# Attention: where GpSimd makes the low parts of a weight piece

**Profile.** How to read it: one execution, slowest core, us unless ns; L and a number is a source line. 1 busy time by engine, 2 the same in 40 slices (tenths; PEclk the granted TensorE clock), 3 DMA queues, 4 the chain that set the end, 5 groups by cost and what they waited for, 6 DMA issues and landing times.

```text
span 688.3 us, 12491 instructions
## 1 busy us (share of the span) xinstructions
PE 663.3 (96%) x4576; PEld 598.4 (87%) x4577; DVE 450.5 (65%) x1051; ACT 301.9 (44%) x704; POOL 294.0 (43%) x314
## 2 busy tenths in 40 slices
PE   5999999789999999999999999999999999999996
PEld 5777777679999999999889989988998899899885
DVE  3677777737888888759466556646655665566463
ACT  2788887235778776625133123313322331333120
POOL 4788878162221222134242453255235424532515
PEclk9899999889999999999999999999999999999998
DMA  6635506258777776621010110011011101110003
GB/s 209 233 104 190 181 22 204 101 172 259 244 249 252 227 237 219 212 65 31 30 34 29 62 62 31 31 62 62 15 48 62 36 27 61 62 32 1 1 0 138
DMA packets 30089, 73.97 MB, mean 107 GB/s; under 512 B 5584, under 2 KB 5584, under 8 KB 30032
## 3 DMA queue, kind: packets, MB, share of 16 engines
q1 hardware_dynamic: 28128, 66.84, 29.7%
q0 software_dynamic: 1584, 5.15, 2.0%
q10 hardware_dynamic: 320, 1.22, 0.5%
HBM read 65.64 MB, written 7.55 MB: 106 GB/s over the span
## 4 chain that ended last, share of the span: by engine, by line
PE 92%; POOL 2%; DVE 2%; DMA 1%; issue 1%; ACT 1%; SPq 0%; DVEq 0%; ACTq 0%
PE wide L1579 28%; PE bank L1549 17%; PE bank L1428 7%; PE wide L1442 6%; PE wide L1549 6%; PE bank L1365 4%; PE bank L1349 4%; PE wide L1317 3%; PE bank L1430 3%; PE wide L1444 3%; PE bank L1503 2%; PE bank L1332 2%; PE wide L1503 1%; PE bank L1291 1%; DMA stages<-in_moe_w 1%
## 5 line engine op out<-in xcount | busy, mean ns | idle before, releaser
L1269 DVE SCALAR_TENSOR_TENSOR acc<-wide,p,acc 128x512 f32<-128x512 f32 x135 | 101.4, 751 | 72.6 <-PE wide L1579 72.6
L578 POOL TENSOR_TENSOR bias<-cum_bc,cum_col 64x64 f32<-64x64 f32 (+4 forms) x80 | 60.9, 770 | 24.6 <-ACT probs L725 19.7
L653 POOL TENSOR_TENSOR wr1l<-stages,wr1h 128x1024 fp32r<-128x1024 f32 x8 | 19.2, 2400 | 103.4 <-ACT wr1h L802 103.4
L653 POOL TENSOR_TENSOR wr0l<-stages,wr0h 128x1024 fp32r<-128x1024 f32 x7 | 16.8, 2401 | 101.2 <-ACT wr0h L802 101.2
L965 DVE CUSTOM_DVE_ANT_0 bias<-wide,bias 64x64 f32<-64x64 f32 (+4 forms) x80 | 37.2, 485 | 31.6 <-PE wide L1322 20.7
L1579 PE MATMUL wide<-wr0h,hT0l 128*128 128x512 f32 x144 | 56.1, 390 | 0.0
L1579 PE MATMUL wide<-wr0h,hT0h 128*128 128x512 f32 x144 | 56.1, 389 | 0.0
L1579 PE MATMUL wide<-wr1h,hT1h 128*128 128x512 f32 x144 | 56.1, 389 | 0.0
L1579 PE MATMUL wide<-wr1h,hT1l 128*128 128x512 f32 x144 | 56.1, 389 | 0.0
L1579 PE MATMUL wide<-wr0l,hT0h 128*128 128x512 f32 x144 | 56.0, 389 | 0.0
L1579 PE MATMUL wide<-wr1l,hT1h 128*128 128x512 f32 x144 | 56.0, 389 | 0.0
(11 more groups left out here) (305 smaller groups left out, 2113.1 us busy)
## 6 DMA issues: line engine op xcount, KB each, us to landing
stages<-in_moe_w SPq DMA_DIRECT2D x96, 512.0 KB, 4.2
cum_bc<-cum_dram SPq DMA_DIRECT2D x6, 576.0 KB, 8.1
x_rows<-x_slots SPq DMA_DIRECT2D x7, 384.0 KB, 4.1
v_nat<-in_v SPq DMA_DIRECT2D x8, 320.0 KB, 3.0
q_raw<-in_q SPq DMA_DIRECT2D x8, 288.0 KB, 4.1
k_raw<-in_k SPq DMA_DIRECT2D x8, 288.0 KB, 4.7
cum_bc<-cum_dram ACTq DMA_DIRECT2D x2, 576.0 KB, 4.8
x_dram<-x_nat SPq DMA_DIRECT2D x1, 1024.0 KB, 5.7
```

The source lines that it names most:

```text
L578: g.tensor_tensor(bias[u % BIASES][0:R, 0:K], cum_bc[0:R, it % 2 * (4 * S) + (2 * pl + hh) * S:][:, 0:K], cum_col[0:R, i, it * 4 + (2 * pl ...
L653: g.tensor_tensor(wr[r % 2][1][:, W2AT:ROUND_W], stage[slot], wr[r % 2][0][:, W2AT:ROUND_W].bitcast(F32), ALU.subtract).then_inc(m["w2_lo" ...
L1269: ins = ve.scalar_tensor_tensor(out=acc[:, t, :], in0=y, scalar=p_, in1=acc[:, t, :], op0=ALU.mult, op1=ALU.add)
```

**Starting point.**

| | before |
|---|---|
| time, median of 3 runs | 689.32 us (688.4 to 690.61) |
| the profiled execution | 690.2 us, span 688.3 us |
| PE busy, whole span | 663.3 us (96%) |
| DVE / ACT / POOL busy | 450.5 / 301.9 / 294.0 us |
| POOL biases (L578) | 80, mean 770 ns, 60.9 us |
| attention, from the first to the last maximum (L965) | 19.7 to about 123 us |

**Task.**

```python
scores = scale * np.matmul(q, k.transpose(0, 1, 3, 2))
cum = np.cumsum(np.maximum(s, 0.0), axis=-1)
bias = -(cum[:, :, :, None] - cum[:, :, None, :])
scores = np.where(causal, -1000000000.0, scores + np.minimum(bias, 0.0))
attn = np.exp(scores - np.max(scores, axis=-1, keepdims=True))
attn = attn / (np.sum(attn, axis=-1, keepdims=True) + 1e-09)
x = np.matmul(attn, v)
...
h = np.maximum(xe @ w1[e], 0.0)      # expert e of the mixture
ye = h @ w2[e]
```

**Change tried.** The four quarters of a pair's low part leave the four last, largest biases of that pair. The first is made behind the second bias of the next pair, the second behind the fourth, the third and fourth behind the sixth; the last pair's four follow the last sums. Order and shape of the operations are otherwise the same.

```diff
-            def split_first(half, x, quarter):
+            QUARTERS = {1: (0,), 3: (1,), 5: (2, 3)}
+            def split_first(pair, quarter):
+                x = pair % 4
                 if quarter == 0:
-                    pool.wait_ge(m["hi_done"], half * 4 + (x + 1))
+                    pool.wait_ge(m["hi_done"], pair + 1)
                 n = PIECE // 4
-                cols = slice(half * (4 * PIECE) + x * PIECE + quarter * n, half * (4 * PIECE) + x * PIECE + (quarter + 1) * n)
+                cols = slice(pair * PIECE + quarter * n, pair * PIECE + (quarter + 1) * n)
...
                     done = it * PAIR_UNITS + (u - 5) // 2
                     if hh == 1 and done >= 0:
                         sums_guarded(done)
-                    if u % PAIR_UNITS >= PAIR_UNITS - 4:
-                        split_first(it // 2, 2 * (it % 2) + pl, u % PAIR_UNITS - (PAIR_UNITS - 4))
+                    if it * 2 + pl > 0:
+                        for quarter in QUARTERS.get(u % PAIR_UNITS, ()):
+                            split_first(it * 2 + pl - 1, quarter)
             for done in (ITERATIONS * PAIR_UNITS - 2, ITERATIONS * PAIR_UNITS - 1):
                 pool.wait_ge(m["exp_done"], 2 * done + 2 + BIASES)
                 sums_guarded(done)
+            for quarter in range(4):
+                split_first(BH // 2 - 1, quarter)
```

**Estimate beforehand.** TensorE was taken to bound the attention stage; closing its idle time of 0.28 us a pair over eight pairs gives 2.2 us, and 689.3 - 2.2 = 687.1 us, 8 times in 10 between 685.2 and 689.3.

**Effect.** The edit cost 0.83% of the run time.

The changed kernel took 695.25 us (median of 5 runs, 693.66 to 696.71) against 689.01 us (5 runs, 687.2 to 690.61) before: the ratio is 1.0083, with a 95% interval of 1.0067 to 1.0099. It is slower by about 6 us, where 2.2 us less had been forecast.

A forecast was written before the change was run, and what follows sets the result against it.

The forecast's parts named there:

- TensorE sets the pace: Attention stage: TensorE was said to be busy 13.33 us of 13.61 and 13.32 of 13.76 in two pairs of heads.
- the sum: Forecast time: 0.28 us of TensorE idle time over eight pairs, 2.2 us, taken from 689.3, giving 687.1 us.
- The late bias at a pair's end: Last 128x576 bias of a pair, queued behind a 0.73 us low; made earlier, the last maximum runs about 0.37 us earlier.
- TensorE's gap there: TensorE's wait before the next pair's first scores, 0.24 us, or 0.45 on the weight loads; claimed to close.
- The price of the gap: Gain claimed for closing TensorE's gap between pairs: 0.28 us a pair, 2.2 us over eight pairs.
- 2.9 us of GpSimd's work merely fill its waits: The four lows, 2.9 us, go into the next pair's small tiles, where GpSimd waits for an exponential anyway.
- The strongest way to a slower kernel: Third and fourth lows behind the sixth bias, stretched by VectorE, delay the 448 wide bias: half a us per pair, about 693 us.
- The chance of 0.05 for slower: Probability given to a slower kernel, beside 0.52 for faster by over 0.3% and 0.43 for within 0.3%.
- The last piece's lows at the end: After the last sums, some 2.9 us later, holding a weight load and x stores; expected hidden by GpSimd's 12.6 us routing wait.

**Why the prediction was wrong.**

**The main cause.** q and k are split like the weights, and their low parts, made by VectorE for the next pair of heads, are operations on two tensors in SBUF. In these traces they don't run at the same time as GpSimd's operations on SBUF: one of the two engines is held until the other is through. The change put two quarters of the weight lows directly before the moment at which the low of q begins, so that GpSimd ran two lows and two 448 wide biases without a gap, and VectorE's instruction was held. It took 2.6 to 2.7 us instead of 0.74 to 0.92, and the low of k 1.5 instead of 0.9. The maxima, exponentials and matmuls behind them came later, and seven pairs of heads, from the second pair's first scores to the routing, took 108.0 us instead of 101.7. With a one-input operation in place of these two, and GpSimd's program as changed, they took 0.73 us, the seven pairs 99.6 us (8.4 less than 108.0), and the kernel 686.6 us instead of 695.25. That the two inputs in SBUF make the difference is the reading; the one-input operation is also of another kind and reads other data, and no run separates these.

The Trainium skill, in "SBUF — State Buffer", section "Who interferes with whom", says that a VectorE instruction with two SBUF inputs contends with a GpSimd instruction that reads SBUF, and one with at most one such input (outside the two-port modes) does not; "Issue order, not op shape, decides who blocks." The traces agree on who contends: the operations on two SBUF tensors were held or held GpSimd's, and the one-input operation did neither (0.73 us, with a 448 wide bias of 0.93 us begun 0.03 us before it). On the order they agree only in part. Where GpSimd was in the middle of an instruction, VectorE was held (2.68 us instead of 0.74). Where the two began within 0.03 us of each other, GpSimd's instruction is the earlier one in the profile and was still the one held (1.54 us instead of 0.94 for a bias, 1.35 instead of 0.73 for a weight low). The same page of the Trainium skill, in its section "SBUF: two separate sides", says that the one that starts first gets the ports that the two share for the whole instruction; here the low of q was held over the rest of a low and over two biases, 1.9 us in all.

**Point by point.**

- *TensorE sets the pace, and it idles 0.28 to 0.44 us a pair.* Right for the kernel before. But the sum treated that idle time as the only thing that the change could move. A stage in which TensorE has 0.3 us of slack in 13.7 is also one in which a delay on VectorE of 1 to 2 us shows: TensorE idled 0.9 us a pair in the changed kernel.
- *The late bias at a pair's end is made early, and TensorE's gap there closes.* This happened: the last maximum followed the one before it at once, and the gap on the weight loads fell from 0.45 to 0.17 us. But the reason given, that the weight lows stand between the large biases, was wrong, and moving them brought nothing. With one-input lows of q and k the kernel took 686.6 us with the weight lows moved and 686.29 with them where they were, 99.6 us for the seven pairs in both, and the gap was closed (0.17 us) in both. The bias had been late because VectorE's lows of q and k had held two of GpSimd's instructions, by 0.6 us each. The price of the gap was about right: without these holds the seven pairs took 99.6 us instead of 101.7, 2.1 us less, where 2.2 us over eight pairs had been forecast.
- *The change adds and removes no instruction, so 2.9 us of GpSimd's work merely fill its waits.* This is the step that failed: the new place was priced at nothing. GpSimd's wait before the first 448 wide bias (1.08 us in the pair shown) was what let VectorE's low of q in. Filled with two lows, it was gone. With these two quarters two biases earlier, and all four still in the small tiles, the low of q took 0.74 us again and the kernel 690.09 us, within 0.3% of the kernel before; the low of k, still held to 1.60 us, goes with the 1.2 us that its seven pairs took longer than before (102.9).
- *The strongest way to a slower kernel: VectorE's work stretches the third and fourth low, the 448 wide bias comes late, about 693 us.* The place was right and the victim wrong, and the size, half a us a pair, was about half of what came (14.8 us instead of 13.7). GpSimd's biases kept their 0.91 us; it was VectorE's instruction that was held. The chance of 0.05 for slower was far too small, since the signs were in the trace of before: a 448 wide bias of 1.54 us beside one of 0.94, and a low of 1.35 beside three of 0.73, each of the long ones starting within 0.03 us of VectorE's low of q or of k.
- *The last piece's lows at the end are hidden by the routing.* Right, though they end 2.8 us behind the last sums where they had ended 1.8 us before them, which is more than the 2.9 us later that was forecast: the kernel before with only these four lows moved behind the last sums took 689.99 us (95% interval of the ratio 0.9991 to 1.0023).

**What stays open.** The 6.3 us of the seven pairs agree with the medians' 6.2, but in the two profiled executions the second pair also began 2.4 us earlier and a stretch of the expert stage took 1.6 us longer at a lower granted clock; whether these two go with the change in each execution is not shown. The early second pair likely does not: over the six kernels profiled it began at 26.0 and twice at 27.5 us with the weight lows moved, and at 26.5, 28.4 and 28.6 with them in place. Of the 1.1 us by which a pair grew, TensorE's idle time is about half; why its own busy time grew too is open. It is not shown either why VectorE got in between two 576 wide biases with the low of k, which in every pair was held for no more than the rest of one GpSimd instruction, and not between two 448 wide ones with the low of q.

**What to carry to other kernels.**

Before work is moved into an engine's waits, ask which other engine uses those waits: two engines whose instructions hold each other up may be kept apart only by them. An instruction held in this way shows no idle time; it shows as a longer instruction, so compare the mean time of one form between places and between runs, and take two durations of the same form (here 0.94 and 1.54 us) as a sign of a hidden partner. Count an operation on two SBUF tensors on VectorE as one that excludes GpSimd's that read SBUF, as all those here do, and place the two, or look for a form with one SBUF input, before the order on GpSimd is tuned. No run here has such a form that also gives the right low parts.

**What was not expected of the hardware.**

The held engine lost more than the length of one instruction of the other: 1.9 us for an instruction of 0.74, while the rest of one GpSimd instruction and two more followed one another without a gap. And GpSimd's smallest operations pay as well: the 128x2 sum behind the two biases took 0.72 us where it takes 0.20 with one-input lows of q and k in the same place. That the kernel before also loses to it, 101.7 against 99.6 us over seven pairs, had not been seen in its profile.
